# Recurrence and two gated layers on one core: the turned decay table, the first load, the first down projection and the first MLP group's vector work rearranged

**Profiler page.** The page is one execution under the profiler, slowest core; times in us unless marked ns, Lnnn a source line. Parts: engine busy times, 40 slices in busy tenths (PEclk is TensorE's granted clock), DMA queues, the critical chain, the costliest instruction groups (busy, mean ns, idle before and its releaser), DMA issues.

```text
span 974.5 us, 13325 instructions
## 1 busy us (share of the span) xinstructions
PE 956.3 (98%) x4642; PEld 786.9 (81%) x4642; DVE 399.3 (41%) x803; ACT 490.4 (50%) x847; POOL 289.3 (30%) x234
## 2 busy tenths in 40 slices
PE   5999999999999999999999999999999999999998
PEld 4878788888888888888887887888888888888887
DVE  5746655555555555555333742311212213113110
ACT  2338766656666676667578753332333233323322
POOL 4644611112122111111000447333333333333332
PEclk9999999999999999999999999999999999999999
DMA  7422111112111111111020230000000000000000
GB/s 306 156 96 100 49 49 49 50 52 76 68 48 48 48 49 48 48 48 49 1 97 1 65 98 1 1 33 0 0 32 0 0 32 0 18 15 0 33 1 32
DMA packets 9539, 46.27 MB, mean 47 GB/s; under 512 B 1184, under 2 KB 1312, under 8 KB 6432
## 3 DMA queue, kind: packets, MB, share of 16 engines
q1 hardware_dynamic: 9504, 45.82, 13.0%
HBM read 41.09 MB, written 4.72 MB: 47 GB/s over the span
## 4 chain that ended last, share of the span: by engine, by line
PE 94%; POOL 2%; DVE 2%; ACT 1%; issue 1%; DMA 0%; DVEq 0%; POOLq 0%; ACTq 0%
PE acc L1150 26%; PE h L1137 13%; PE h L1139 13%; PE h L1138 13%; PE acc L1154 13%; PE y_ps L1119 4%; PE a_ps L1091 4%; PE a_ps L1095 3%; PE y_ps L1114 2%; PE y_ps L1065 1%; POOL w_sb L402 1%; PE h L1095 1%; PE acc L1119 1%; POOL g_sb L410 1%; DVE g_sb L900 0%
## 5 line engine op out<-in xcount | busy, mean ns | idle before, releaser
L1150 PE MATMUL acc<-g_sb,w_sb 128*128 128x512 f32 x1152 | 302.0, 397 | 0.0
L1150 PEld LDWEIGHTS acc<-g_sb,w_sb 128*128 128x128 f32 x1152 | 211.6, 189 | 41.9
L1137 PE MATMUL h<-x_sb,w_sb 128*128 (+1 forms) x576 | 230.1, 399 | 2.6 <-ACT hidden L546 2.6
L1139 PE MATMUL h<-x_sb,w_sb 128*128 (+1 forms) x576 | 225.6, 392 | 0.0
L1138 PE MATMUL h<-x_sb,w_sb 128*128 (+1 forms) x576 | 225.5, 391 | 0.0
L410 POOL TENSOR_TENSOR g_sb<-hidden,g_sb 128x512 fp32r<-128x512 f32 x96 | 123.2, 1285 | 241.4 <-ACT g_sb L526 241.4
L909 DVE SCALAR_TENSOR_TENSOR hidden<-h,hidden 128x512 f32<-128x512 f32 x96 | 66.4, 692 | 293.4 <-ACT hidden L622 280.0
L622 ACT ACTIVATE hidden<-h 128x512 f32<-128x512 f32 x96 | 57.4, 598 | 252.2 <-PE h L1139 252.2
L1154 PE MATMUL acc<-g_sb,w_sb 128*128 128x512 f32 x576 | 163.4, 391 | 0.3
L526 ACT ACTIVATE g_sb<-hidden 128x512 fp32r<-128x512 f32 x192 | 117.8, 626 | 69.8 <-PE acc L1154 45.4
L1137 PEld LDWEIGHTS h<-x_sb,w_sb 128*128 128x128 f32 x576 | 109.1, 189 | 24.6 <-issue 3.2
(11 more groups left out here) (118 smaller groups left out, 918.7 us busy)
## 6 DMA issues: line engine op xcount, KB each, us to landing
ring<-loads SPq DMA_DIRECT2D x22, 1152.0 KB, 5.0
x_sb<-weights SPq DMA_DIRECT2D x16, 384.0 KB, 5.7
ring<-weights SPq DMA_DIRECT2D x16, 384.0 KB, 3.0
out<-x_sb SPq DMA_DIRECT2D x5, 768.0 KB, 3.3
hidden<-loads SPq DMA_DIRECT2D x1, 1152.0 KB, 9.2
x_sb<-loads SPq DMA_DIRECT2D x1, 1152.0 KB, 11.3
out<-ring SPq DMA_DIRECT2D x3, 256.0 KB, 2.1
u_sb<-u_rows SPq DMA_DIRECT2D x1, 192.0 KB, 2.4
```

Of the source, the lines that this page charges most:

```text
L1137: nc.tensor.matmul(h_ps[i][:, :], wt[0], xs[0], start=k == 0, stop=False)
L1139: op = nc.tensor.matmul(h_ps[i][:, :], wt[1], xs[0], start=False, stop=k == KT - 1)
L1150: nc.tensor.matmul(acc[c][:, :], w_sb[:, part, f, DM + c * P:DM + (c + 1) * P], g_sb[:, i, 0, :], start=f == 0 and part == 0, stop=False)
```

**Timings so far.**

- time, median of 3 runs: 974.82 us (974.14 to 975.01)
- profiled execution, its own time: 976.18 us
- its span: 974.5 us
- mean granted TensorE clock: 0.996
- PE busy: 956.3 us, 98% of the span
- ACT / DVE / POOL busy: 490.4 / 399.3 / 289.3 us
- PE's share of the chain that ended last: 94%

**Task.**

```python
# r, k, v: (4, 8, 768, 48); w, u: (8, 48); all float32
for t in range(S):                       # linear recurrence over 768 tokens
    cur = np.einsum('bhd,bhe->bhde', u[None] * kt, vt)
    y[:, :, t] = np.einsum('bhd,bhde->bhe', rt, state + cur)
    state = w[None, :, :, None] * state + np.einsum('bhd,bhe->bhde', kt, vt)
x = y.transpose(0, 2, 1, 3).reshape(3072, 384)
h = x @ w_in                             # first MLP: 384 -> 2048 -> 384
g = h * np.tanh(softplus(h))
x = g @ w_out
h = np.maximum(x @ w_in2, 0.0)           # second MLP, same sizes
out = h * h @ w_out2
```

**Change tried.** Five things are rearranged. (1) The turned decay table: ScalarE reads each power table backwards into `pt_sb` as soon as it is scanned, and TensorE transposes those four blocks; the transposes of the unreversed table, their two copies and the products with the flip matrix are gone. (2) The first load comes as two DMAs, r and k by channel first, the rest behind it, and `u` after both; the first two units do their scores ahead of both outer products, and the vector engine does three of the first scalings ahead of the first masks. (3) The first down step is cut in two parts (rounded, then rest) about unit 6 of tile 1. (4) In the first MLP's first group the vector engine follows a list of its own: masks, gates and rests in turn, and `take_y` last. (5) Weight slices 5 to 12 are split earlier, on ScalarE and GpSimd, and slices 13 to 15 on GpSimd in one place.

```diff
 W1STAGE = (X2SLOTS * KT * TOK - LCOLS) // WCOLS
 W2STAGE = 2 * LCOLS // WCOLS
 W1_DVE = 2
-W1_EARLY = 9
+W1_EARLY = 13
 GROUP = 4
 GROUPS = FT // GROUP
 AHEAD = 2 * PAIRS
...
         last_out = ring[:, 0, 0:KT * TOK].rearrange("p (o c t) -> p o c t", o=1, c=KT)
         w2_stage = ring[:, :, :].rearrange("p a b -> p (a b)")
-        flip = at_sb[:, 0, 0, :]
         zeros = at_sb[:, 0, 1, :]
-        turn_a, turn_b = y_sb[:, :], at_sb[:, 1, 0, :]
         room = x2_sb[:, :, :, :].rearrange("p a b c -> p (a b c)")
...
             b, p = divmod(u, PAIRS)
             first, second, y = a_ps, b_ps, y_ps
             if isinstance(j, int) and j == 0:
-                if u % 2:
+                if u % 2 == 0:
                     first, second = acc[0], acc[1]
                 if b % 2:
                     y = acc[2]
...
         @block.sync
         def _(sp):
             sp.dma_start(wd_sb[:, :], w_rows).then_inc(decays_in, 16)
+            sp.dma_start(ring[:, 0, 0:KN0], loads[0, 0, :, 0:KN0]).then_inc(first_rk, 16)
+            sp.dma_start(ring[:, 0, KN0:LCOLS], loads[0, 0, :, KN0:LCOLS]).then_inc(ring_in[0], 16)
             sp.dma_start(u_sb[:, :], u_rows).then_inc(u_in, 16)
-
-            sp.dma_start(ring[:, 0, :], loads[0, 0]).then_inc(ring_in[0], 16)
             out_of_range = sp.alloc_register("sp_general")
             sp.wait_ge(decided, 1)
             sp.reg_load(out_of_range, general[:, :])
...
         def _(pool):
             nc.gpsimd.memset(ident[:, :], 0.0).then_inc(consts, 1)
             nc.gpsimd.memset(mask[:, :], 1.0).then_inc(consts, 1)
-            nc.gpsimd.memset(flip, 0.0).then_inc(consts, 1)
             nc.gpsimd.memset(ones[:, :], 1.0).then_inc(consts, 1)
-            pool.wait_ge(consts, 4)
+            pool.wait_ge(consts, 3)
             nc.gpsimd.affine_select(out=ident[:, :], in_=ident[:, :], compare_op=ALU.not_equal, fill=1.0,
                                     base=0, pattern=[[-1, P]], channel_multiplier=1).then_inc(consts, 1)
-
-            nc.gpsimd.affine_select(out=flip, in_=flip, compare_op=ALU.not_equal,
-                                    fill=1.0, base=-(P - 1), pattern=[[1, P]],
-                                    channel_multiplier=1).then_inc(consts, 1)
             nc.gpsimd.affine_select(out=mask[:, :], in_=mask[:, :], compare_op=ALU.is_gt, fill=0.0,
                                     base=0, pattern=[[1, P]], channel_multiplier=-1).then_inc(consts, 1)
...
                 nc.gpsimd.tensor_tensor(dq3, rn, knh, ALU.mult).then_inc(rk, 1)
                 pool.wait_ge(rk, n + 1)
                 if is_start(n):
-                    pool.wait_ge(turned, 4)
+                    pool.wait_ge(turned, 2 + PAIRS)
                 nc.gpsimd.tensor_tensor(kn, kn, pt_sb[:, :, :].rearrange("p a b -> p (a b)"),
                                         ALU.mult).then_inc(ktok, 1)
+                if is_start(n):
+                    pool.wait_ge(u_in, 16)
                 nc.gpsimd.tensor_tensor(dq_sb[:, :], dq_sb[:, :], u_sb[:, :], ALU.mult).then_inc(rku, 1)
             def batch_end(j, b):
...
                     following = batch_after(*now) if now and not (last_tile(now[0]) and now[1] == BATCH - 1) else None
                     if following:
                         batch(*following)
-                    if is_start(j):
-                        for f in range(W1_EARLY + 4 * i, min(W1_EARLY + 4 * i + 4, FT)):
+                    if is_start(j) and i == 1:
+                        for f in range(W1_EARLY, FT):
                             split_weights(w1_stage, w1_in, f)
                     if following:
                         batch_end(*following)
...
                 split_weights(w1_stage, w1_in, f)
             batch_end(1, 0)
             batch(1, 1)
-            for f in (5, 6):
+            for f in range(5, 9):
                 split_weights(w1_stage, w1_in, f)
             batch_end(1, 1)
-            split_weights(w1_stage, w1_in, 7)
+            for f in range(9, 11):
+                split_weights(w1_stage, w1_in, f)
             batch(1, 2)
+            for f in range(11, W1_EARLY):
+                split_weights(w1_stage, w1_in, f)
             batch_end(1, 2)
-            split_weights(w1_stage, w1_in, W1_EARLY - 1)
             mlp1_tile(0)
             with pool.Fori(1, TILES - 2) as j:
                 mlp1_tile(j)
...
                 for f in range(GROUP):
                     gate(0, f)
                     if f < GROUP - 1:
-                        split_weights(w1_stage, w1_in, 5 + f)
+                        split_weights(w1_stage, w1_in, 5 + 2 * f)
+                        split_weights(w1_stage, w1_in, 6 + 2 * f)
                 round_x(1, 0)
                 nc.scalar.preload_act_table_set("trig_and_small")
                 for f in range(GROUP):
...
                 round_g(0, 2)
                 gate(0, 5)
                 round_g(0, 3)
-                split_weights(w1_stage, w1_in, 8)
+                split_weights(w1_stage, w1_in, 11)
+                split_weights(w1_stage, w1_in, 12)
                 gate(0, 6)
                 round_x(1, 1)
-                split_weights(w1_stage, w1_in, 9)
                 gate(0, 7)
                 nc.scalar.preload_act_table_set("trig_and_small")
                 for f in range(GROUP, 2 * GROUP):
...
                 nc.scalar.preload_act_table_set("silu_and_others")
                 for f in range(GROUP, 2 * GROUP):
                     round_g(0, f)
-                for f in range(10, 13):
-                    split_weights(w1_stage, w1_in, f)
             def relu_step(j, f, rounds=True):
                 t = FT * j + f
...
             nc.scalar.preload_act_table_set("silu_and_others")
-            act.wait_ge(turned, 1)
-            nc.scalar.activation(turn_a, b_ps[:, 0:DM], ACT.Copy)
-            nc.scalar.activation(turn_b, y_ps[:, 0:P], ACT.Copy).then_inc(turned, 1)
-            act.wait_ge(turned, 3)
+            for p in range(PAIRS):
+                act.wait_ge(powers, 4 + p)
+                nc.scalar.activation(pt_sb[:, p, :], pw_sb[:, p, CHUNK - 1::-1], ACT.Copy).then_inc(turned, 1)
+            act.wait_ge(turned, 1 + PAIRS)
             nc.scalar.activation(pt_sb[:, :, :].rearrange("p a b -> p (a b)"), a_ps[:, :],
                                  ACT.Copy).then_inc(turned, 1)
-            act.wait_ge(consts, 8)
+            act.wait_ge(consts, 6)
             early = {4: 0, 6: 1, 9: 2, 11: 3, 13: 4}
             for u in range(UNITS):
                 b, p = divmod(u, PAIRS)
...
             dve.wait_ge(decided, 1)
-            dve.wait_ge(u_in, 16)
             out_of_range = dve.alloc_register("dve_general")
             dve.reg_load(out_of_range, general[:, :])
             with dve.If_ne(out_of_range, 0):
...
             def first_hats(p):
                 cols = slice(p * CHUNK, (p + 1) * CHUNK)
-                wait_loaded(dve, 0, 0)
+                dve.wait_ge(first_rk, 16)
                 rt = loaded(0, 0)[:, RT0:RT0 + PAIRS * CHUNK][:, cols]
                 kt = loaded(0, 0)[:, KT0:KT0 + PAIRS * CHUNK][:, cols]
                 nc.vector.tensor_tensor(rt, rt, pw_sb[:, p, 0:CHUNK], ALU.mult)
...
                                         ALU.subtract).then_inc(x2_rest, 1)
-            for p in range(2):
+            for p in range(PAIRS - 1):
                 inverse_powers(p)
                 first_hats(p)
-            dve.wait_ge(consts, 8)
-            for u in range(UNITS):
+            dve.wait_ge(consts, 6)
+            mask_scores(0, 0)
+            mask_scores(0, 1)
+            diag_sum(0, 0)
+            inverse_powers(PAIRS - 1)
+            first_hats(PAIRS - 1)
+            for u in range(2, UNITS):
                 b, p = divmod(u, PAIRS)
                 mask_scores(0, u)
-                if u < 2:
-                    inverse_powers(u + 2)
-                    first_hats(u + 2)
-                if u == 2:
-                    diag_sum(0, 0)
                 if p == 0 and b > 0:
                     take_y(0, b - 1)
-                if u == 1:
+                if u == 2:
                     make_hats(0, 1)
-                    continue
-                prepare_batch(0, u)
+                elif u == 3:
+                    diag_sum(0, 1)
+                else:
+                    prepare_batch(0, u)
                 if u in (8, 10):
                     split_weights(w1_stage, w1_in, (u - 8) // 2)
                 if p == 1 and b > 0:
...
             make_hats(1, 2)
             diag_sum(1, 2)
+            def first_tile_group():
+
+                rest_x(1, 1)
+                mask_scores(1, 8)
+                mask_scores(1, 9)
+                update_state(1, 8)
+                make_hats(1, 3)
+                gated(0, 4)
+                gated(0, 5)
+                mask_scores(1, 10)
+                update_state(1, 9)
+                gated(0, 6)
+                gated(0, 7)
+                rest_g(0, 4)
+                rest_g(0, 5)
```

(96 more changed lines are left out.)

**Estimate beforehand.** TensorE, busy in 98% of the span, sets the end; wins in its first 110 us should reach it. 4.0 + 1.2 + 2.0 = 7.2 us gives 967.6 us, 8 times in 10 between 965.0 and 971.5.

**Effect.** Change in run time: -0.6%.

The changed kernel takes 969.06 us (median of 6, 968.27 to 969.41) against 974.71 us for the kernel before (6, 974.14 to 975.98): 5.65 us less, a ratio of 0.994 with a 95% interval of 0.9927 to 0.9952. The forecast was 967.6 us, with 965.0 to 971.5 as its range.

The account below looks back on a forecast made before the run.

Parts of the forecast that it names:

- The start: Prologue: earlier table, masks and diagonal sum win 4.0 of 5.1 us, as the second load may then be waited for.
- The 2 us given to the table: Prologue, first outer product: without flip products the table is ready about 3 us earlier, GpSimd's product starts at about 8 us.
- the 2 us left for the order: Prologue, before unit 4: masks and sum moved forward remove most of TensorE's 1.84 and 1.24 us waits.
- holding back part of the waits: Prologue: only 4.0 us of the 5.1 counted, because the second load may now be what is waited for.
- The first down step: Six rounded matmuls take 2.70 us against a later step's 1.62; starting half before unit 6 fills gaps: 1.2 us.
- The first group: TensorE's 2.1 us wait for ScalarE's gate vanishes with the rests ahead of the last sum for y: 2.0 us.
- The weight slices: Earlier weight splits sit where ScalarE and GpSimd look idle, so they are given no price.
- The other side: Weight splits in the first gates delay gates or next batch's k; TensorE stalls, clock slows: 977.5 us; slower 0.03.

**Why the prediction was right in its direction and range, and where its terms were off.**

The main cause of the gain is the rearranged start, and in it the order of the first units. With the start's changes alone (turned table, split first load, first units reordered) the kernel took 970.34 us against 974.74 us before: 4.4 of the 5.65 us. With the other three parts as well it is 1.3 us faster, where 3.2 us had been forecast for them.

- **The start, forecast at 4.0 us: 4.4 us, the mechanism right, the size partly by luck.** The forecast saw two steps in series, the table that holds the first outer product and the diagonal sum that holds GpSimd's next batch. Both are there. The new table alone gave 0.7 us (974.01 against 974.74 us; 1.5 us at the first up step of its trace); TensorE's two waits at the fifth unit stayed at 1.67 and 1.25 us. Once the first masks and the sum came forward as well, and the load was split, TensorE was busy 12.5 instead of 9.9 us between 12 and 25 us, and both waits were gone. The 2 us given to the table were too much, and the 2 us left for the order were too little; the two errors offset each other in the sum. The reason for holding back part of the waits was sound: GpSimd's next batch now waits 0.50 us for its load.
- **The first down step, forecast at 1.2 us: mis-sized, from one execution's slow stretch.** The step that failed is reading 2.70 us for six matmuls as what the step costs. In that execution the granted clock was 0.53 to 0.62 there; with the table alone and with the start alone, the same undivided step took 1.64 us. Putting the undivided step back into the changed kernel costs 0.9 us (969.95 against 969.06 us): there it stands behind a 1.38 us wait for a mask, the granted clock falls to 0.71 and 0.50, and the six matmuls take 2.81 us. So the split does win something among the other changes, but this does not add up with the rest: it also brings TensorE to its next wait sooner. The wait for the sum for y (the vector engine's addition that completes a batch's output) was 1.41 us, and 0.60 us when the step was whole.
- **The first group, forecast at 2.0 us: the wait went, and its gain was given back.** The forecast had the 2.1 us wait for ScalarE's gate vanish once the rests (what rounding leaves of the hidden slices) were taken earlier. It is gone, but waits of 1.41, 1.26 and 0.34 us stand in the group instead, 3.0 us against 2.4 us before. The 1.26 us is the next batch's scaling, stretched from 0.68 and 0.69 to 1.73 and 2.32 us by two weight slices on GpSimd; with GpSimd's slices moved later it went, and with it the 0.34 us, but waits of 1.02 and 0.64 us came further on and the kernel took 969.84 us.
- **The weight slices, forecast at nothing because ScalarE and GpSimd looked idle there: this was the step that failed most.** Putting them back where they were raises the changed kernel to 972.70 us, 3.6 us more, and above the start alone. The forecast put the old gate wait down to the place of the rests in the vector engine's list. It was mostly three weight slices beside them: four rests took 7.00 us before, and in the same place of the list without slices 3.13 us, with 0.63 us of wait left. The new list without the new slice places is a loss, since the stretched rests then hold the sum for y, TensorE waits 3.21 us, and the granted clock behind that wait is 0.57. But the price depends on the list: with the old list, the new slice places and the split step together took 970.22 us, no better than the start alone.
- **The other side (977.5 us, by slices that delay gates or the next batch's k).** The delay exists: behind two slices instead of one, GpSimd's products for the next batch run beside the first two gates, which take 2.78 instead of 1.29 us. But TensorE waits only 0.34 us behind them.

The Trainium skill, page "SBUF — State Buffer", section "Who interferes with whom", says that a vector instruction with two SBUF inputs contends with a GpSimd instruction that reads SBUF, and calls the port pair that they share an exclusive lock. The traces agree: gates, scalings and rests, all with two SBUF inputs, are stretched 1.6 to 3.4 times in the first group beside GpSimd's tensor operations, and in the changed kernel the two stretched scalings end 0.55 and 0.56 us after the weight slices beside them (slices ending at 82.35 and 84.58 us, scalings at 82.90 and 85.14).

What stays open: where the 1.3 us lie, and their shares. Between the traces of the changed kernel and of the start alone, 1.0 us of 1.4 us of span stands between the first and the second up step, where TensorE's program is the same in both, and 0.1 us behind them; whether the pace there goes with the kernel or with the execution is not shown. Taking out one part of the changed kernel costs 0.9 us (the split), 1.2 us (the list) or 3.6 us (the slices), which is 5.7 us in sum; these are not shares but signs that each part needs the others. The first two are differences between medians of four to six executions and about as large as that 1.0 us; only the cost of the slices is far beyond it.

**What to carry to other kernels.**

Price the instructions of an engine that looks idle by what runs beside them: GpSimd operations beside two-input vector work cost the vector engine 1.5 to 3.9 us at a time here, and moving them moved a wait. Before a slow row is booked as a gain, see in the windows whether the granted clock was down in that execution. And where several small reorderings share one chain, test them by leaving each out: here the new vector list and the split step without the new slice places took 972.70 us, and 970.34 us with none of the three.

**What the runs showed of the hardware.**

The granted clock falls behind some waits and not behind others of the same length: after the 2.08 us wait for the gate it was 0.65 in the kernel before (108 to 112 us), after 2.07 us it was 0.57 with the table alone (106 to 110 us), and after 2.08 us it was 1.00 with the start alone (104 to 108 and 108 to 112 us).

The first up step begins at the lower pace in every kernel, though the granted clock is shown as 1.00 there. How long this lasts differs: timeline of the changed kernel, where the pitch of the 512-column matmuls (from one start to the next) goes from 0.43 to 0.23 us at the seventh matmul, and of the start alone, where it is 0.43 us to the last of the nine. The last row of each is the start of the second up step.

```profile
53.83 0.63 PE L1171 MATMUL h<-x_sb,w_sb 128*128 128x512 f32 x1
54.25 0.53 PE L1169 MATMUL h<-x_sb,w_sb 128*128 128x512 f32 x1
54.62 0.40 PE L1170 MATMUL h<-x_sb,w_sb 128*128 128x512 f32 x1
...
56.41 0.48 PE L1169 MATMUL h<-x_sb,w_sb 128*128 128x512 f32 x1
```

```profile
54.98 0.63 PE L1165 MATMUL h<-x_sb,w_sb 128*128 128x512 f32 x1
55.41 0.63 PE L1166 MATMUL h<-x_sb,w_sb 128*128 128x512 f32 x1
...
57.71 0.48 PE L1164 MATMUL h<-x_sb,w_sb 128*128 128x512 f32 x1
```

The second up step starts 4.86 us after the first in the changed kernel and 5.86 us after it with the start alone: 1.0 us between single executions of two kernels whose TensorE program is the same up to there. Of the six kernels with this start, one execution of each, two show about 4.9 us and four 5.7 to 5.9 us. The Trainium skill, page "TensorE: Matmul & The Clock Gate", section "What's actually happening", says that the same kernel can start with a different number of slow matmuls from run to run; the traces agree as far as they go, with 6 and 9 of them at the slow pitch in two kernels whose start is the same.
